# Gate products with the gate's weights stationary, and the second MoE's first chunk placed between the last down steps

**Trace summary.** One profiled execution on the slowest core, in us unless ns is written; L12 is line 12 of the kernel. 1 busy time (PEld: TensorE's weight loads), 2 busy tenths in 40 slices (PEclk: granted clock), 3 DMA queues, 4 the chain that ended last, 5 costly groups with the idle time before them and its releaser, 6 DMA issues.

```text
span 1252.8 us, 19662 instructions
## 1 busy us (share of the span) xinstructions
PE 1202.7 (96%) x6715; PEld 1073.9 (86%) x6715; DVE 894.3 (71%) x1556; ACT 685.1 (55%) x1223; POOL 643.1 (51%) x393
## 2 busy tenths in 40 slices
PE   4878999999999999999999999999999998999998
PEld 4777889999999999998878888888888887898776
DVE  6999998899999940356575464646464647887876
ACT  5667776676777753442243333333333336878776
POOL 1867865556665567753487666666666630000000
PEclk8699999999999999999999999999999999999999
DMA  9034332233223322332233222222222122222230
GB/s 168 9 100 144 120 102 92 94 109 102 94 92 110 110 89 98 118 113 81 68 106 105 68 92 67 90 69 85 74 77 81 44 76 68 68 68 85 85 126 34
DMA packets 150486, 112.10 MB, mean 89 GB/s; under 512 B 34832, under 2 KB 124944, under 8 KB 150416
## 3 DMA queue, kind: packets, MB, share of 16 engines
q1 hardware_dynamic: 150416, 111.19, 29.2%
HBM read 104.09 MB, written 7.08 MB: 89 GB/s over the span
## 4 chain that ended last, share of the span: by engine, by line
PE 78%; DVE 11%; ACT 7%; issue 2%; POOL 1%; DMA 0%; DVEq 0%; SPq 0%; POOLq 0%; ACTq 0%
PE ps L725 15%; PE ps L897 15%; PE ps L739 14%; PE ps L958 14%; PE ps L634 4%; PE ps L1075 4%; PE ps L1053 4%; PE ps L605 3%; PE ps L615 2%; DVE work L1461 2%; DVE top L1459 2%; ACT m_r L1393 1%; ACT m_d L1390 1%; PE ps L594 1%; ACT m_r L1395 1%
## 5 line engine op out<-in xcount | busy, mean ns | idle before, releaser
L1858 POOL TENSOR_TENSOR w_lo<-w_raw,w_hi 128x1024 fp32r<-128x1024 f32 x90 | 218.7, 2431 | 117.4 <-ACT w_hi L1105 117.3
L1105 ACT ACTIVATE w_hi<-w_raw 128x1024 fp32r<-128x1024 f32 (+1 forms) x172 | 179.4, 1044 | 1.6 <-PE ps L897 1.0
L1459 DVE MAX8 top<-work 128x8 f32<-128x576 f32 x216 | 152.2, 745 | 0.0
L725 PE MATMUL ps<-x_hi,w_hi 128*128 128x384 f32 (+3 forms) x384 | 129.5, 337 | 1.7 <-DVE h_lo L1572 1.7
L725 PE MATMUL ps<-x_hi,w_lo 128*128 128x384 f32 (+3 forms) x384 | 128.7, 335 | 0.0
L725 PE MATMUL ps<-x_lo,w_hi 128*128 128x384 f32 (+3 forms) x384 | 128.5, 335 | 0.0
L1865 POOL TENSOR_TENSOR ha_lo<-h_f,ha_hi 128x384 fp32r<-128x384 f32 (+1 forms) x72 | 71.9, 998 | 93.9 <-ACT ha_hi L1182 93.9
L897 PE MATMUL ps<-w_hi,h_lo 128*128 128x512 f32 x296 | 117.2, 396 | 0.0
L897 PE MATMUL ps<-w_lo,h_hi 128*128 128x512 f32 x296 | 117.0, 395 | 0.0
L897 PE MATMUL ps<-w_hi,h_hi 128*128 128x512 f32 x296 | 115.2, 389 | 0.0
L1461 DVE MATCH_REPLACE8 work<-top,work 128x576 f32<-128x576 f32 x144 | 105.7, 741 | 0.0
(11 more groups left out here) (183 smaller groups left out, 3292.4 us busy)
## 6 DMA issues: line engine op xcount, KB each, us to landing
w_raw<-in_moe_w SPq DMA_DIRECT2D x288, 256.0 KB, 3.0
w_raw<-in_moe_w_in SPq DMA_DIRECT2D x32, 256.0 KB, 2.7
w_raw<-in_moe_w_out SPq DMA_DIRECT2D x32, 256.0 KB, 3.0
spill<-y_out SPq DMA_DIRECT2D x5, 768.0 KB, 3.8
y_in<-spill SPq DMA_DIRECT2D x5, 768.0 KB, 4.4
q_parts<-in_q SPq DMA_DIRECT2D x18, 128.0 KB, 3.2
vones<-in_v SPq DMA_DIRECT2D x8, 256.0 KB, 4.9
out<-acc SPq DMA_DIRECT2D x8, 256.0 KB, 2.6
```

The lines of the kernel that those rows point to most:

```text
L725: last = nc.tensor.matmul(ps[:, bank, 0:w], wt[:, s, 0, c * P:(c + 1) * P], xt[:, c, token:token + w], start=(n == 0), stop=(n == len(term ...
L1105: return nc.scalar.activation(dst, src, ACT.Copy)
L1459: last = v_.max(top[:, b, op // 2, :], src)
L1858: g_.tensor_tensor(w_lo[:, s, :, :].rearrange("p a n -> p (a n)"), w_raw[:, s, :, :].rearrange("p a n -> p (a n)"), w_hi[:, s, :, :].rearr ...
```

**Old kernel.**

| what | value |
|---|---|
| measured, median of 3 | 1255.6 us (1254.61 to 1258.02) |
| the profiled execution's own time | 1254.9 us |
| its span in the profile | 1252.8 us |
| PE busy | 1202.7 us, 96% |
| DVE, ACT, POOL busy | 894.3, 685.1, 643.1 us |
| share of the chain that ended last | PE 78%, DVE 11%, ACT 7% |

**Task.**

```python
# attention: q, k, v are (2, 8, 576, 64); each row keeps its 32 highest scores, softmax, times v
x = attn_out.transpose(0, 2, 1, 3).reshape(1152, 512)
# first MoE: 8 experts, every token through all of them, w1 (8, 512, 1024), w2 (8, 1024, 512)
logits = x @ w_gate                       # (1152, 8)
P = np.exp(logits - logits.max())
for _ in range(8):                        # Sinkhorn
    P /= P.sum(1, keepdims=True) + 1e-09
    P /= P.sum(0, keepdims=True) + 1e-09
    P *= N / E
for e in range(E):
    out += P[:, e:e + 1] * (np.maximum(x @ w1[e], 0.0) @ w2[e])
# second MoE: w_in (512, 2048), w_out (2048, 512)
h = out @ w_in
sp = np.where(h > 20.0, h, np.log1p(np.exp(np.minimum(h, 20.0))))
return (h * np.tanh(sp)) @ w_out
```

**Modification.** The gate's products are turned round. Before, each 128-token block of x was stationary and 16 gate columns (high and low parts of 8) moved: 9 tiles x 4 x 2 products. Now the gate's weights are stationary and 384 tokens move: 3 groups x 4 x 2 products, in one block between the up and the down product of a chunk. ACT copies the three results out, and nine transposes in the next chunk bring them back to tokens on the partitions. Two chunks are given to this instead of four, so the Sinkhorn steps begin two chunks earlier.

The second MoE's first chunk goes up while the first MoE's last down steps are still on PE, half before the last quarter of them and half after. Its first pass is cut in units of 384 and 256 tokens, not two of 320. The PSUM banks, the places of h_hi and h_lo and the orders on ACT and DVE are rearranged for that; in the last chunk, the clip and the table functions of its first unit stand ahead of the rest of the chunk before.

```diff
-        X2_BANKS = [HB_BANK, HB_BANK + 1, HB_BANK] + [YB_BANK + t for t in range(PASSES[0] - BLK)]
-        Y2_BANKS = ((2, 3, 4, 5, 6), (7, 2, 3, 4))
+        X2_BANKS = [HB_BANK + 1, HB_BANK, HB_BANK + 1] + [YB_BANK + t for t in range(PASSES[0] - BLK)]
+        Y2_BANKS = ((2, 3, 5, 6, 7), (4, 2, 3, 5))
-        LOGIT_CHUNKS = -(-NT * DC * 2 // (3 * DC + 3 * BLK))
+        LOGIT_CHUNKS = 2
+            if k == 0:
+                return [(2 * F, 0, 0, BT), (2 * F + 1, BT, BT, PASSES[0] * P - BT)]
-        H2_BANKS = (HB_BANK, HB_BANK + 1, 7)
+        H2_BANKS = (HB_BANK, HB_BANK + 1, YB_BANK + BLK - 1)
...
             def logits():
 
-                for t in range(NT):
-                    for c in range(DC):
-                        for x in (x_hi, x_lo):
-                            last = nc.tensor.matmul(ps[:, S_BANK, t * GW:(t + 1) * GW],
-                                                    x[:, c, t * P:(t + 1) * P], wg[:, c, :],
-                                                    start=(c == 0 and x is x_hi), stop=(c == DC - 1 and x is x_lo))
-                            yield
+                pe.wait_ge(wg_split, 2)
+                pe.wait_ge(x_split, NT)
+                for g in range(NT // BLK):
+                    terms = [(x, c) for c in range(DC) for x in (x_hi, x_lo)]
+                    for n, (x, c) in enumerate(terms):
+                        last = nc.tensor.matmul(ps[0:GW, LOGIT_BANKS[g], 0:BT], wg[:, c, :],
+                                                x[:, c, g * BT:(g + 1) * BT],
+                                                start=(n == 0), stop=(n == len(terms) - 1))
+                    last.then_inc(lt_ready, 1)
+
+            def logits_transposed():
+                pe.wait_ge(lt_copied, NT // BLK)
                 for t in range(NT):
-                    ...
-            for n in range(LOGITS, GMAX):
-                next_chunk(n, small=small)
+                    last = nc.tensor.transpose(ps[:, S_BANK, t * GW:(t + 1) * GW],
+                                               lt_place(t // BLK)[:, t % BLK * P:(t % BLK + 1) * P], ident[0:GW, 0:GW])
+                last.then_inc(lg_ready, 1)
+
+            next_chunk(LOGITS, logits)
+            next_chunk(LOGITS + 1, logits_transposed)
...
+            pe.wait_ge(c_done, 4 * PAIRS - 1)
+            x2_transposed(0)
             pe.wait_ge(c_done, 4 * PAIRS)
-            x2_transposed(0)
             x2_transposed(1)
-            for n, _ in enumerate(down_pair(E - 1, NP - 1)):
+            for n, _ in enumerate(down_pair(E - 1, NP - 1), start=1):
+                if n == steps_down // 4:
+                    x2_transposed(2)
                 if n == steps_down // 2:
-                    x2_transposed(2)
-            for t in range(3, PASSES[0]):
-                x2_transposed(t)
+                    pe.wait_ge(x2_split, BLK)
+                    up2_unit(0, u0, token0, width0)
+                    x2_transposed(3)
+                    x2_transposed(4)
+                if n == steps_down // 4 * 3:
+                    pe.wait_ge(x2_split, PASSES[0])
+                    up2_unit(0, u1, token1, width1)
...
-            for u, token, at, w in units_of(0):
-                pe.wait_ge(x2_split, -(-(token + w) // P))
-                up2_unit(0, u, token, w)
             up2(1)
             up2(2)
...  ACT
+            x2_high(0)
+            first_weights(0)
+            x2_high(1)
+            x2_high(2)
+            first_weights(1)
+            x2_high(3)
+            x2_high(4)
+            first_inverse(u0, width0)
+            first_inverse(u1, width1)
+            activated_hi(0, u0, at0, width0)
...
+                if F == 2 * NF2 - 2:
+                    first_inverse(u_0, width_0)
...  DVE
+            for t in range(BLK):
+                x2_low(t)
+            for i in range(BLK):
+                add_tile(E - 1, i)
+            clipped(u0, width0)
             x2_low(3)
             x2_low(4)
             clipped(u1, width1)
+            activated(u0, width0)
+            add_tile(E - 1, BLK)
+            activated(u1, width1)
             weights_low(AHEAD)
+            clipped(u2, width2)
+            add_tile(E - 1, BLK + 1)
+            add_tile(E - 1, BLK + 2)
+            activated_low(0, u0, at0, width0)
...
+                if F == 2 * NF2 - 2:
+                    u, token, at, w = units_of(F + 1)[0]
+                    clipped(u, w)
                 activated(u0, width0)
```

More of the change, by code:

```diff
@@ L162, in build @@
         first_used = sem("first_used")
+        lt_ready, lt_copied = sem("lt_ready"), sem("lt_copied")
         wg_split, lg_ready, lg_copied, gate_step = sem("wg_split"), sem("lg_ready"), sem("lg_copied"), sem("gate_step")
@@ L244, in build, with lt_place @@
         STEPS = 7
+        LOGIT_BANKS = (S_BANK + 1, PT_BANK, O_BANK)
+        def lt_place(g):
+            return m_r[0:GW, g, 0:BT]
         def sums_read(i):
@@ L385, in units_of @@
             k = F // NF2
+            if k == 0:
+                return [(2 * F, 0, 0, BT), (2 * F + 1, BT, BT, PASSES[0] * P - BT)]
             parts = 2 if F == 2 * NF2 - 1 else PARTS[k]
-            first = F * PARTS[0] if k == 0 else NF2 * (PARTS[0] - PARTS[1]) + F * PARTS[1]
+            first = NF2 * (PARTS[0] - PARTS[1]) + F * PARTS[1]
             w = PASSES[k] * P // parts
@@ L419, in hidden2 @@
         def hidden2(t, F, at, w):
-            return t[:, 2 * (F % 2):2 * (F % 2) + 2, :].rearrange("p b n -> p (b n)")[:, at:at + w]
+            return t[:, 4 + 2 * (F % 2):6 + 2 * (F % 2), :].rearrange("p b n -> p (b n)")[:, at:at + w]
         w1_v = w1.rearrange("e (c p) m -> e p c m", p=P)
@@ L719, in first_keys, with up @@
                     queries_transposed(0, 3)
-            def up(s, token, w, bank, ready, small=iter(())):
+            def up(s, token, w, bank, ready):
                 terms = [(wt, xt, c) for c in range(DC) for wt, xt in ((w_hi, x_hi), (w_hi, x_lo), (w_lo, x_hi))]
@@ L729, in up, with down @@
                         last.then_inc(ready, 1)
-                    next(small, None)
-            def down(s, hidden, tiles, bank, first, final, bank_read, small=iter(())):
+            def down(s, hidden, tiles, bank, first, final, bank_read):
                 hi, lo = hidden
@@ L760, in down_first, with up_a @@
                                  start=(f == 0), stop=(f == NF - 1)).then_inc(first_used, 1)
-            def up_a(e, f, small=iter(())):
+            def up_a(e, f):
                 if isinstance(e, int) and e == 0:
@@ L773, in up_a, with down_a @@
                 first_tile, tiles = part_a(e)
-                up(f % RING, first_tile * P, tiles * P, HA_BANK, ha_ready, small)
-            def down_a(e, f, small=iter(())):
+                up(f % RING, first_tile * P, tiles * P, HA_BANK, ha_ready)
+            def down_a(e, f):
                 if isinstance(e, int) and e == 0:
@@ L787, in down_a, with down_before @@
                 hidden = [lambda r, t=t: t[:, f % 2, r:r + P] for t in (ha_hi, ha_lo)]
-                down(f % RING, hidden, part_a(e)[1], YA_BANK, f == 0, f == NF - 1, bank_read, small)
-            def down_before(e, f, small=iter(())):
+                down(f % RING, hidden, part_a(e)[1], YA_BANK, f == 0, f == NF - 1, bank_read)
+            def down_before(e, f):
                 if f > 0:
-                    down_a(e, f - 1, small)
+                    down_a(e, f - 1)
                 elif not isinstance(e, int) or e > 0:
-                    down_a(e - 1, NF - 1, small)
+                    down_a(e - 1, NF - 1)
             pe.wait_ge(q_low0, 1)
@@ L820, in _, with next_chunk @@
             tile_body(NT - 1, FULL1, FULL1, following=False)
-            def next_chunk(n, between=lambda: None, small=iter(())):
-                up_a(n // NF, n % NF, small)
+            def next_chunk(n, between=lambda: None):
+                up_a(n // NF, n % NF)
                 between()
-                down_before(n // NF, n % NF, small)
+                down_before(n // NF, n % NF)
             pe.wait_ge(x_copied, NT - 1)
@@ L837, in logits @@
             def logits():
-                for t in range(NT):
-                    for c in range(DC):
-                        for x in (x_hi, x_lo):
-                            last = nc.tensor.matmul(ps[:, S_BANK, t * GW:(t + 1) * GW],
-                                                    x[:, c, t * P:(t + 1) * P], wg[:, c, :],
-                                                    start=(c == 0 and x is x_hi), stop=(c == DC - 1 and x is x_lo))
-                            if t == NT - 1 and c == DC - 1 and x is x_lo:
-                                last.then_inc(lg_ready, 1)
-                            yield
-            pe.wait_ge(wg_split, 2)
-            pe.wait_ge(x_split, NT)
-            small = logits()
-            for n in range(LOGITS, GMAX):
-                next_chunk(n, small=small)
+                pe.wait_ge(wg_split, 2)
[9 more added lines that the diff above has]
```

(92 more changed lines are left out.)

**Outcome.** Run time went down by 0.64%.

The changed kernel takes 1247.89 us (median of 4 runs, 1246.58 to 1248.96), against 1255.53 us before (1254.61 to 1258.02). The ratio is 0.9936, with a 95% interval of 0.9918 to 0.9953: 7.6 us less. The execution in the profile took 1248.96 us, its span is 1247.0 us.

A forecast was written before the change was run, and what follows sets the result against it. PE was taken to set the time in all three places, mostly by its own work. From 1255.6 us, 3.1 (gate's products), 2.1 (second MoE's start) and 1.1 (end) came off: 1249.3 us, range 1246.3 to 1252.3.

The forecast's parts named there:

- The gate's products: 72 small products at 8.3 us become 24 products at 4.2 us and nine transposes at about 1 us: 3.1 us less.
- the term for the second MoE's start: PE's waits and slow products where the second MoE begins, 6.1 us at most; 2.1 us of gain counted.
- The wait for the third unit: Second MoE's start: activation on DVE and ACT only about 2 us earlier, so PE stands there for 2 to 3 us.
- the first wait of 1.80 us: Second MoE's start: PE's wait for the first unit's bank goes, with the first chunk begun some 5 us earlier.
- The slow stretch: Second MoE's start: 13 products behind the first wait at 0.267 instead of 0.147 us, 1.6 us more, at clock near half.
- The slow stretch that I thought possible behind the wait for the third unit: Second MoE's start: the longer wait there perhaps brings a slow stretch over more products than before.
- the three waits of 0.42, 0.53 and 0.43 us: Second MoE's start: PE's later waits behind the 1.31 us one, listed within the 6.1 us at most.
- the step that I called neutral: Second MoE's first pass: units of 384 and 256 cost what two of 320 do.
- The end: PE's 1.35 us wait for the last chunk's low part: that part comes about 1.4 us earlier, 1.1 us gained.
- No gain at all, the case against: Logits block holds back down product and weights' splits, longer slow stretch: 1256 us; chances within 0.3% 0.12, slower 0.03.

**Why the prediction was right, and which term was too small.**

The kernel became 7.6 us faster (1247.89 us against 1255.53, ratio 0.9936, 0.9918 to 0.9953). The main cause is that PE, which is busy for 96% of the span, lost less time in three places. By starts of products in the two traces: 2.8 us at the gate's products, 3.7 us where the second MoE begins (2.6 us of it from beginning its first chunk 4.9 us earlier, with the orders on ACT and DVE and the banks that go with that, and 1.0 us from the cut into 384 and 256), 1.4 us at the last chunk. I had predicted 1249.3 us from 3.1, 2.1 and 1.1 us. The direction and the range held; the term for the second MoE's start was the wrong size.

**The gate's products: 3.1 us predicted, 2.8 measured.** Four chunks with 72 small products took 24.80 us where four plain ones take 16.76 (4.19 each), so one small product cost 0.112 us though only 16 columns move. I had put it at 0.115 us, and the nine transposes at about 1 us. Now 24 products of 384 columns go at 0.173 us (4.16 us in all), and the chunk with the nine transposes is 0.84 us longer than a plain one: 8.04 - 4.16 - 0.84 leaves 3.0 us at the place. Of that 0.2 us are lost on the way to the second MoE, where the Sinkhorn products stand on other chunks: two more of the short chunks carry some (4.42 and 4.33 us, not 4.19), and one fewer of the long ones (6.94 us, not 7.18). With this part alone in the old kernel the time was 1252.85 us beside 1256.35, and the stretch from the gate to the second MoE took 548.54 us, as in the full change (548.55; before 551.36). The 16 columns alone do not set a small product's cost: the nine transposes move 16 columns too and start 0.065 us apart, with a stationary block of 16 partitions by 128 columns and not 128 by 128. That the 0.112 us is the swap of the full block fits this, and the loads of before begin 0.11 us apart there, but no run varied the block alone. The Trainium skill, "TensorE: Matmul & The Clock Gate", section "LDWEIGHTS (loading the stationary operand)", has a load's time in ns as the stationary operand's columns over 1.2, whatever the number of partitions; for 128 columns that makes an estimate of 107 ns. The small products of this trace, 112 ns each, agree with it. The transposes, 65 ns each with 128 columns on 16 partitions, do not, nor do the records of the loads, 0.19 us with 128 columns and 0.094 with 16; there the measurement decides.

**The wait for the third unit: right.** A unit is the part of a chunk's up product that goes into one PSUM bank. Three banks take turns, so the fourth unit waits until the first has been activated, and the sixth waits for the third. I forecast that the first wait of 1.80 us would go, and that DVE and ACT would bring the third unit's activation forward by only about 2 us, so that PE would stand there for 2 to 3 us. Measured: 2.29 us forward, a wait of 2.26 us. With the first chunk put back behind the down steps, and ACT and DVE in their order of before there, the sixth unit began 24.80 us after the first transpose, against 22.05 with the change and 24.34 before, and the kernel took 1251.5 us.

**The slow stretch: wrong as a cost.** I put the 1.6 us that 13 products lost at a granted clock near half, behind the first wait, on the list of what could be won. They were not on the path in the kernel before. With the new gate products alone the same wait of 1.80 us came with full clock behind it (1.00, which is 2.4 GHz); PE only reached the next wait earlier and stood there for 2.57 us, not 1.31, and the sixth unit began after 24.40 us, as before (24.34). That unit is released by DVE, not by PE, and the 1.6 us are less than the 2.57 us that PE stood there without them. The slow stretch that I thought possible behind the wait for the third unit did not come about either: behind 2.26 us of waiting the clock was 1.00.

**What I left out, 1.4 us.** I booked 2.1 us for the start in all, about what the third unit was to come forward, and that leaves nothing for the three waits of 0.42, 0.53 and 0.43 us behind it. They are one of 1.07 us now, and from the sixth unit to the sixth chunk's down product PE needs 39.63 us, not 41.01. The reason is the step that I called neutral: "units of 384 and 256 cost what two of 320 do". As work they do, 0.173 + 0.120 us for 2 x 0.147. But with units of 320 put back in chunks 1 to 15 and all else as changed, the three waits returned (0.37, 0.53, 0.43 us) and the same stretch took 40.92 us; less 0.28 us won ahead of it, the cut is worth 1.0 us. Of the 1.29 us about 0.3 is work moved ahead of the wait, 0.6 the difference between three waits and one, and 0.4 three shorter pauses that units of 320 have in the next three chunks. The place of the first chunk is worth the other 2.6 us (24.34 to 21.77 us with units of 320). The two do not simply add: with the cut but with the first chunk put back, the two stretches took 65.8 us together, against 65.4 before, and a stretch of 6 us at half clock stood in the second of them, so what the cut alone would bring is not shown.

**The end: 1.1 us predicted, 1.4 measured.** The wait of 1.35 us for the last low part is gone. With ACT's and DVE's order of before in the last two chunks it was back at exactly 1.35 us, and the stretch up to the last product took 157.58 us against 156.15. I had booked 0.25 us less than the wait, and no remainder of the wait is left.

**No gain at all, the case against,** was that the gate's products in one block would hold up the chunk's down product and the weights, and the clock would fall for longer. The down product began 0.17 us behind the last gate product, with no wait, and no wait above 0.15 us and no slow stretch followed in the next 90 us; behind the wait for the third unit the clock was 1.00.

**What to carry to other kernels.**

When few columns move against a full stationary block, read what such a product adds from start to start (0.112 us here, for 16 columns) and consider turning the operands round: many columns against a narrow stationary operand, with transposes afterwards (0.84 us for nine here). A slow stretch or a wait on the busiest engine can be worth nothing if the next point that it must pass is released by another engine and comes later still; follow the chain from the point of release backwards, and take as the gain how far that release moves. And two ways to cut a chunk that are equal in work need not be equal where buffers rotate: the cut decides how much work stands ahead of each wait.

**What the runs showed that I had not expected.**

The granted clock after a wait did not follow from the wait's length alone. A wait of 1.80 us was followed by a clock of 0.53 over the next 3.5 us in the kernel before, and by 1.00 in the kernel with the new gate products alone; waits of 2.01, 2.26 and 2.32 us were followed by products at full pace, waits of 2.57 and 2.78 us by 0.50 (1.2 GHz). The stretch of before (us, PE busy, PEld, DVE, ACT, POOL, granted clock, DMA share, GB/s):

```profile
1044.08:1047.58 3.50, 3.50 (x14) 3.50 (x15) 2.37 (x6) 1.42 (x4) 0.00 (x0) 0.53 0.27 90
```

The same place of the code lay at 475.00, 477.09, 476.89, 476.91, 475.29 and 477.33 us in the six traces, ahead of everything that was changed, while the 548.5 us behind it agreed within 0.06 us in the five that have the new gate products. So these 2 us of spread arise ahead of that place, where the attention runs, and stretches between marks in a trace can tell parts of 1 us apart that four timed runs cannot, as long as no slow stretch falls into one trace and not into the other.
